# Three changes of order in a fused attention, token mixer, Fourier mixer and MLP kernel: a token product ahead of a product, fold halves behind a sum, row transposes in groups of eight

## The diff under test

In the first pair the token product of tile 4 moves ahead of the second product, and its wait. In the second pair of each Fourier chapter the second fold is split: the sum of the two residual tiles stays where it was, and the two operations that fold the halves of that sum go behind the second hidden sum. In the pairs with a whole event of row transposes at the end (`BLOCKS`, four pairs that are not grouped) the two groups of four transposes stand together, behind two `down` products, instead of with one between them.

```diff
-            def fold_even(b, a):
-                n, i = NA * b + a, (NA * b + a) % 2
+            def fold_even_sum(b, a):
+                n = NA * b + a
                 dve.wait_ge(o_added, NC * b + NA + a + 1)
...
                     link(nc.vector.tensor_tensor(ssum[:, 0:DM], u[:, NC * b + a, :], u[:, NC * b + NA + a, :], ALU.add))
+
+            def fold_even_halves(b, a):
+                i = (NA * b + a) % 2
                 nc.vector.tensor_tensor(eo[b][:, i, 0:FH], ssum[:, 0:FH], ssum[:, DM:FH:-1], ALU.add)
                 nc.vector.tensor_copy(eo[b][:, i, FH:FH + 1], ssum[:, FH:FH + 1])
+
+            def fold_even(b, a):
+                fold_even_sum(b, a)
+                fold_even_halves(b, a)
...
                 hidden_sum(p, 1, 0, 2)
                 if fourier and j == 1:
-                    fold_even(ch - 1, 1)
+                    fold_even_sum(ch - 1, 1)
...
                 hidden_lo(p, 1, h0l[:, first], snap[:, 0, :], h0h[:, first])
                 if fourier and j == 1:
                     hidden_sum(p, 2, 2, 5)
+                    fold_even_halves(ch - 1, 1)
                     fold_odd(ch - 1, 1)
...
                 if p == 0:
+                    token_mix(1, 4)
                     pe.wait_ge(block_lo, 4)
                 elif j == 0:
                     pe.wait_ge(block_lo, 2 * event(ch, NA))
                 bank_read(p, 7)
                 product(p, A12, B21, bank[7], True)
-                if p == 0:
-                    token_mix(1, 4)
...
-                for i, ns in enumerate(((3, 4), (5, 6), (7, 8), (9, 10)) if grouped(p) else ((7,), (8,), (9,), (10,))):
+                apart = ((7,), (8,), (9,), (10,))
+                if any(units is blocks for blocks in BLOCKS):
+                    apart = ((7, 8), (), (9,), (10,))
+                for i, ns in enumerate(((3, 4), (5, 6), (7, 8), (9, 10)) if grouped(p) else apart):
                     for n in ns:
                         down(p - 1, n)
                     if i < 3:
                         side(p, 2 + i)
```

## The computation

```python
# attention with decay, per block of 64 rows: out = (q k^T * decay) v + q_dec kv_state; x is (2, 768, 512)
x = attention_out.transpose(0, 2, 1, 3).reshape(B, S, H * D)
...
def _moe_ref(x, w_tok1, w_tok2, w_ch1, w_ch2):
    xt = x.transpose(0, 2, 1)
    h = np.maximum(xt @ w_tok1, 0.0) @ w_tok2          # token products
    u = x + h.transpose(0, 2, 1)
    return u + np.maximum(u @ w_ch1, 0.0) @ w_ch2      # 512 -> 1536 -> 512

def _moe2_ref(x, w_ch1, w_ch2):
    mixed = np.real(np.fft.fft(np.fft.fft(x, axis=1), axis=2))
    u = x + mixed
    mu, var = mean(u), variance(u)                     # over the last axis
    un = (u - mu) / np.sqrt(var + 1e-06)
    return u + np.maximum(un @ w_ch1, 0.0) @ w_ch2     # 512 -> 2048 -> 512
```

## Where the time went without the edit

| | |
|---|---|
| time, median of 3 runs | 558.36 us (558.11 to 560.03) |
| the profiled execution | 558.7 us, span 556.9 us |
| TensorE (PE) busy | 551.8 us, 99% of the span |
| VectorE (DVE) busy | 367.3 us, 66% |
| ScalarE (ACT) busy | 252.2 us, 45% |
| GpSimd (POOL) busy | 257.3 us, 46% |
| granted TensorE clock | 9 tenths or more in all 40 slices |
| TensorE idle ahead of the up products' first matmuls (L1600, 392 of them) | 0.4 us in all, 0.2 of it for `tl` from VectorE L856 |
| chain that ended last | TensorE 91%; no other engine over 2% |

### Its profile

The page is one execution under the profiler, slowest core; times in us unless marked ns, Lnnn a source line. Parts: engine busy times, 40 slices in busy tenths (PEclk is TensorE's granted clock), DMA queues, the critical chain, the costliest instruction groups (busy, mean ns, idle before and its releaser), DMA issues.

```text
span 556.9 us, 9234 instructions
## 1 busy us (share of the span) xinstructions
PE 551.8 (99%) x3389; PEld 495.4 (89%) x3389; DVE 367.3 (66%) x641; ACT 252.2 (45%) x508; POOL 257.3 (46%) x285
## 2 busy tenths in 40 slices
PE   8999999999999999999999999999999999999998
PEld 6889889989999998998888899988999889989996
DVE  6975877566775985478889854788773544444433
ACT  2675335546554544335554443255454334434430
POOL 3664444353657753216686542166653333233301
PEclk9999999999999999999999999999999999999999
DMA  8960303843211212022022120120222221222142
GB/s 324 409 262 2 114 0 107 192 129 85 66 62 56 76 58 75 21 58 76 20 75 77 56 77 21 56 77 19 77 77 75 77 74 60 75 77 67 29 152 113
DMA packets 31806, 50.16 MB, mean 90 GB/s; under 512 B 2698, under 2 KB 12946, under 8 KB 31762
## 3 DMA queue, kind: packets, MB, share of 16 engines
q1 hardware_dynamic: 31168, 47.73, 26.1%
q0 software_dynamic: 448, 1.71, 1.0%
q10 hardware_dynamic: 146, 0.13, 0.1%
HBM read 44.84 MB, written 3.15 MB: 86 GB/s over the span
## 4 chain that ended last, share of the span: by engine, by line
PE 91%; DVE 2%; DMA 2%; issue 1%; POOL 1%; SPq 1%; ACT 1%; DVEq 0%; ACTq 0%; POOLq 0%
PE banks L1310 15%; PE banks L1311 15%; PE banks L1309 15%; PE banks L1600 12%; PE banks L1603 12%; PE banks L1602 11%; DMA kns<-kn_dram 2%; PE banks L1393 2%; PE banks L1381 2%; PE banks L1437 1%; PE banks L1335 1%; PE banks L1457 1%; PE banks L1369 1%; DVE al L856 1%; PE banks L1418 1%
## 5 line engine op out<-in xcount | busy, mean ns | idle before, releaser
L434 POOL TENSOR_TENSOR w2l<-raw,w2h 128x512 fp32r<-128x512 f32 x56 | 74.9, 1339 | 147.0 <-ACT w2h L570 147.0
L1600 PE MATMUL banks<-th,al 128*128 128x384 f32 x392 | 132.4, 338 | 0.4 <-DVE tl L856 0.2
L1603 PE MATMUL banks<-th,ah 128*128 128x384 f32 x392 | 131.9, 337 | 0.0
L1602 PE MATMUL banks<-tl,ah 128*128 128x384 f32 x392 | 131.3, 335 | 0.0
L856 DVE TENSOR_TENSOR al<-raw,ah 128x512 fp32r<-128x512 f32 (+1 forms) x112 | 90.4, 826 | 7.3 <-ACT ah L570 6.5
L570 ACT ACTIVATE snap<-banks 128x384 f32<-128x384 f32 x84 | 41.1, 490 | 115.2 <-PE banks L1603 115.2
L1186 DVE TENSOR_TENSOR snap<-banks,snap 128x384 f32<-128x384 f32 x84 | 46.4, 552 | 59.0 <-PE banks L1603 58.8
L1600 PEld LDWEIGHTS banks<-th,al 128*128 128x128 f32 x392 | 73.5, 187 | 5.9 <-DVE snap L1186 0.7
L932 DVE SCALAR_TENSOR_TENSOR h0l<-snap,h0h 128x384 fp32r<-128x384 f32 x56 | 39.5, 706 | 56.9 <-ACT h0h L767 56.9
L1602 PEld LDWEIGHTS banks<-tl,ah 128*128 128x128 f32 x392 | 73.7, 188 | 3.8
L1603 PEld LDWEIGHTS banks<-th,ah 128*128 128x128 f32 x392 | 73.7, 188 | 0.0
(11 more groups left out here) (188 smaller groups left out, 908.5 us busy)
## 6 DMA issues: line engine op xcount, KB each, us to landing
raw<-w1b_dram SPq DMA_DIRECT2D x16, 512.0 KB, 3.4
raw<-w2b_dram SPq DMA_DIRECT2D x32, 256.0 KB, 2.6
raw<-w2a_dram SPq DMA_DIRECT2D x24, 256.0 KB, 2.8
kTs<-kT_dram SPq DMA_DIRECT2D x8, 384.0 KB, 8.1
qTs<-qT_dram SPq DMA_DIRECT2D x8, 384.0 KB, 10.2
vns<-vn_dram SPq DMA_DIRECT2D x8, 384.0 KB, 8.6
raw<-w1a_dram SPq DMA_DIRECT2D x6, 512.0 KB, 4.0
raw<-w1a_dram SPq DMA_DIRECT2D x24, 128.0 KB, 2.5
```

What stands on the lines that cost most here:

```text
L434: return nc.gpsimd.tensor_tensor(o, i0, i1, ALU.subtract)
L1600: mm(o[:, 0:HALF], al[:, a, cols], th[b][:, t, k, :], start=start and k == 0, stop=False, skip_group_check=True)
L1602: mm(o[:, 0:HALF], ah[:, a, cols], tl[b][:, t, k, :], start=False, stop=False, skip_group_check=True)
L1603: last = mm(o[:, 0:HALF], ah[:, a, cols], th[b][:, t, k, :], start=False, stop=(k == 1), skip_group_check=True)
```

## A guess before measuring

The prediction took TensorE to bound the kernel, busy 551.8 of 556.9 us. From 558.36 us it took 0.35 for the token product, 0.3 for the transposes and 0 for the fold, giving 557.7 us, range 556.9 to 558.6.

## On the chip

About level: a run takes 0.14% more time than it did.

The kernel took 559.06 us (median of 22 runs, 558.54 to 561.09), the kernel before 558.19 us in the runs beside it: ratio 1.0014, 95% interval 1.0008 to 1.002. It is 0.9 us slower by the medians and 0.8 us by the ratio, a difference clear of the noise; the prediction was 0.65 us faster.

A forecast was written before the change was run, and what follows sets the result against it.

The forecast's parts named there:

- still lands over 1 us early: Pair after grouped transposes: first group's result comes 0.7 us later, yet the block its second product awaits arrives over 1 us early.
- The seam: Row transposes: one seam less in each of four pairs, 4 x 0.08 = 0.3 us gained.
- The token product ahead of the second product: First pair: a token product of about 1.4 us covers the second product's pause; about 0.35 us gained and kept.
- The fold halves: Second fold: hidden low part and next hidden sum come earlier, halves later; only VectorE's order is freed, gain 0.
- The rival that the prediction named: Halves delay odd fold and up weights; TensorE waits about 1.5 us in both second Fourier pairs, about 560.7 us; held unlikely.

## Review

### Why the prediction was wrong

It forecast 557.7 us (556.9 to 558.6) and 0.65 us of gain; measured were 559.06 us beside 558.19, 0.9 us slower (ratio 1.0014, 1.0008 to 1.002).

**The main cause is the grouping of the row transposes.** With it alone the kernel took 559.75 us beside 558.35, 1.4 us more than the kernel before (ratio 1.0023, 1.0015 to 1.0032); with the other two edits and no grouping it took 558.1 us beside 558.35 (ratio 0.9995, 0.9986 to 1.0004). In the four pairs that end with eight transposes (here called grouped) it moves the first four behind one more down product, 0.7 us later. VectorE, which works off its instructions in the order of the program, stood 1.65 us instead of 0.96 for the block made from them, and passed the delay on to the up weights and to the layer-norm statistics behind them. GpSimd waits for these statistics before it takes the root of the variances, and its weight combinations and the low part of the second down weights (`w2l`) stand behind that root. Before the change `w2l` ended 0.28 us ahead of the start of its matmul; measured against TensorE it now comes 0.55 us later. So TensorE's step to that matmul grew from 0.23 to 0.56 us, and the next by 0.11 us: 0.43 us of loss at 271 us, and 0.42 us at 383 us. With the statistics taken ahead of the blocks and the grouping kept, the kernel took 558.05 us beside 558.27 (ratio 0.9995) and both stops were gone: the link is VectorE's order. GpSimd's own work is not: with one of its block sums put behind the down weights both stops stayed.

A further 0.25 us went at 415 us, in the pair behind the fourth grouped event, by another way. No statistics stand there. GpSimd's block sums came late, so its `w2l` ended at 414.46 us instead of 413.49, VectorE's hidden low part beside it took 1.45 us instead of 0.91, and the hidden sum behind that was late for its product. In the kernel with one block sum put behind the down weights the same hidden low part took 0.56 us and TensorE lost nothing at this place; that kernel was slower for other stops. So the run bears the chain out, but it moved more than this one link.

By the trace of the whole change the parts add up: 0.33 us gained in the first pair, 0.02 us by the fold halves, and 1.14 us lost by the grouping (0.43 and 0.42 us at the two stops, 0.25 us at 415, 0.12 us where a later transpose group waits for its bank, 0.10 us won back at the third grouped event, the rest under 0.05 us): 0.8 us slower.

**The step that failed: the late block "still lands over 1 us early".** The prediction saw that the first group's result would come 0.7 us later, followed the block to its own reader on TensorE, the next pair's second product, and found slack there; so it put the lateness at nothing. No product ever waited for that block. It did not follow what stands behind the block on VectorE's queue, and whose results GpSimd needs; there `w2l` had been only 0.28 us ahead of its matmul, and the lateness cost 1.1 us.

**The seam: a wrong term.** It was priced at 4 x 0.08 us of gain, the 0.08 us that the first matmul behind a group takes more than the others (0.31 instead of 0.23 us), with each transpose taken to cost the same in a longer row. Eight took 0.79 us to the next matmul, two groups of four 0.36 us each: 0.07 us more, which cancels the 0.08 us. The starts of the single transposes show why: they are 0.11 us apart inside a group, and only the last is cheap, 0.03 us to the matmul behind it. A seam less is also a cheap last transpose less. The one gain, 0.10 us, came at the third grouped event, where the first four had been held back for their bank before the change (0.41 us to the next matmul). With eight in a row and the first four on time, the kernel took 558.35 us, the same as the kernel before (ratio 1.0, 0.9991 to 1.0009).

**The token product ahead of the second product: right.** The second product stood for the low part of its block, and the token product covers that pause. Predicted was a gain of 0.35 us; the traces show 0.30 to 0.33 us, with the grouping and without. It was not timed alone, and that the gain is kept to the end holds only without the grouping: in the whole change it is more than used up at 271 us.

**The fold halves: total right, reason wrong.** The prediction put them at 0, because TensorE showed no idle time there. That was read from the first Fourier chapter. In the second, the last product of the second pair began 0.46 us after the matmul before it, waiting for the hidden sum. The edit did remove that (0.17 us), and the gain of about 0.4 us was given back 5 us later: the next pair's first product, 0.23 us behind its predecessor before, was now 0.71 us behind, waiting for the hidden low part `h1l`. VectorE has the same work up to that point in either order, and `h1l` ended no earlier: with this edit alone at 312.52 us, in a run that was 0.27 us ahead since before these pairs, instead of 312.79. Timed alone this edit gave 558.36 us beside 558.27 (ratio 1.0002, 0.9993 to 1.0011). The rival that the prediction named, 1.5 us of waiting in both second pairs because of the halves, did not come; a wait for later work of VectorE did, but it only gave back what the edit had won, and only in the second Fourier chapter.

### What to carry to other kernels

On a kernel whose busiest engine hardly stands still, an instruction moved later by 0.7 us has to be followed along the whole queue of the engine that reads it, and along every engine that waits for anything behind it there, not only to its own consumer. Moving an independent piece of work (here 1.9 us of statistics) into the wait ahead of the late result hides such a delay. A wait taken away inside a stretch in which another engine's total work sets the pace comes back at the stretch's end, and a gain per seam has to be read from a row with the new group length before it is multiplied.

### What the runs showed of the hardware

- Transposes of 128x128 f32: four from start to the next matmul took 0.36 us, eight 0.79 us. They start 0.11 us apart, and the matmul behind the last starts after 0.03 us. The first matmul behind a group took 0.31 to 0.32 us to its successor instead of 0.23, whatever the group's length.
- A matmul for which TensorE had stopped took about 0.1 us longer to its successor than one in the stream (0.34 instead of 0.23 us, 128x512). A stop costs more than the idle time that the rows print: 0.43 us where they print 0.17.
- VectorE instructions with both inputs in SBUF stretch beside GpSimd. The low part of 768 columns of up weights took 0.95 us before the change where GpSimd stood still (at 206 us) and 2.06 us beside GpSimd's block sums; the statistics, with one input, took 0.67 to 0.70 us with GpSimd at work or not. In the pair behind the fourth group the hidden low part ended a fixed time after GpSimd's `w2l`: `w2l` ended at 413.49 before and 414.46 after, the hidden low part at 413.90 and 414.89, 0.41 and 0.43 us later. The Trainium skill, "SBUF — State Buffer", section "Who interferes with whom", says that such an instruction contends with GpSimd instructions that read SBUF, because its second input comes through the read interface that the two engines share, and that the shared port pair is an exclusive lock. These two traces agree: the VectorE instruction ended about 0.4 us behind GpSimd's, wherever that fell. So a GpSimd instruction put elsewhere is not free. With one block sum postponed, the kernel took 563.03 us, about 4 us more than with the whole change, and a hidden low part for which TensorE then stood took 1.61 us and ended at 276.76 us, again 0.41 us behind GpSimd's `w2l` (276.35).
